# Moving routing chains behind another group of matrix products, and a scatter's wait behind a skipped block

### What is the reference?

```python
# 1. linear attention with decay, 8 heads of 48
state = alpha[:, :, t, :, None] * state + einsum('bhd,bhe->bhde', k[:, :, t], v[:, :, t])
y[:, :, t] = einsum('bhd,bhde->bhe', q[:, :, t], state)
# 2. mixer: over tokens, then over channels
u = x + (relu(x.T @ w_tok1) @ w_tok2).T
x = u + relu(u @ w_ch1) @ w_ch2
# 3. one of 8 experts for each token, chosen in token order
logits = x @ w_gate;  local_gate = sigmoid(x @ w_local)
e = argmax(logits[s]) if s == 0 or local_gate[s] < 0.5 else the expert of token s-1
p = softmax(logits[s])
out[s] = p[e] * (relu(x[s] @ w1[e]) @ w2[e])
```

### What does the change do?

- The steps TS, TC and T of chunk 0 leave the token mix (U) and stand behind the third S1 group of the first half block of `c0` (chunk 2, first block); its M stands behind the sixth group. 
- Chunk 1: the logits move half a block later in `c0`, TS, TC and T to behind the third S1 group of `c1`, M behind its sixth; the V steps follow.
- Chunk 2: TS and TC stay behind the second S1 group of `c`, T moves behind the third; M moves from behind the fourth group to behind the sixth.
- The first twelve E steps, which all stood in `c1`, are spread: four in `c0`, eight in `c1`.
- GpSimd no longer waits for the landing of its last scatter before it looks whether the last block is skipped; it waits behind the block (and at the head of the block, if that runs).

```diff
-    steps += [u[0], v0[0], u[1], v0[1]] + turned(0) + [u[2], v0[2]] + u[3:5] + [("M", 0)] + u[5:]
+    steps += [u[0], v0[0], u[1], v0[1], u[2], v0[2]] + u[3:]
...
-    behind(c0, 0, l1[0])
-    behind(c0, 1, l1[1])
-    behind(c0, 2, *l1[2:])
-    behind(c0, 5, *turned(1))
-    behind(c0, 6, v1[0])
-    behind(c0, 7, v1[1])
-    behind(c0, 8, v1[2], ("M", 1))
     pieces = [("E", e, c) for e in range(EARLY) for c in range(N_SPLIT)]
-    for n in range(N_SPLIT):
-        behind(c1, n, pieces.pop(0))
+    for x, after in ((c0, (0, 1, 9, 11)), (c1, (0, 1, 4, 6, 7, 9, 10, 11))):
+        for n in after:
+            behind(x, n, pieces.pop(0))
+    behind(c0, 2, *turned(0))
+    behind(c0, 5, ("M", 0))
+    behind(c0, 6, l1[0])
+    behind(c0, 7, l1[1])
+    behind(c0, 8, *l1[2:])
+    behind(c0, 11, v1[0])
+    behind(c1, 0, v1[1])
+    behind(c1, 1, v1[2])
+    behind(c1, 2, *turned(1))
+    behind(c1, 5, ("M", 1))
     steps += c0 + c1
...
     behind(c, 0, *l2)
-    behind(c, 1, v2[0], *turned(2))
-    behind(c, 2, v2[1])
-    behind(c, 3, ("M", 2))
+    behind(c, 1, v2[0], ("TS", 2), ("TC", 2))
+    behind(c, 2, v2[1], ("T", 2))
     behind(c, 4, v2[2])
+    behind(c, 5, ("M", 2))
...
-            def scatter(q, h):
+            def scatter(q, h, landed=True):
...
-                pool.wait_ge(scattered, (2 * q + h + 1) * 16)
+                if landed:
+                    pool.wait_ge(scattered, (2 * q + h + 1) * 16)
...
-                scatter(q, 1)
+                scatter(q, 1, landed=q < E - 1)
...
                     used.enter_context(pool.If(owners[o] < E))
+                    if o == 0:
+                        pool.wait_ge(scattered, 2 * E * 16)
                     meta(E + o)
                     scatter(E + o, 0)
                     scatter(E + o, 1)
+            pool.wait_ge(scattered, 2 * E * 16)
```

### Where does the old version spend its time?

One profiled execution on the slowest core, in us unless ns is written; L12 is line 12 of the kernel. 1 busy time (PEld: TensorE's weight loads), 2 busy tenths in 40 slices (PEclk: granted clock), 3 DMA queues, 4 the chain that ended last, 5 costly groups with the idle time before them and its releaser, 6 DMA issues.

```text
span 458.0 us, 7580 instructions
## 1 busy us (share of the span) xinstructions
PE 435.7 (95%) x2980; PEld 419.8 (92%) x2980; DVE 271.5 (59%) x529; ACT 164.0 (36%) x323; POOL 75.1 (16%) x96
## 2 busy tenths in 40 slices
PE   4999899999999999999999998999999999999993
PEld 3998889999999989989899997988899999999993
DVE  6878743647548263273659785466366585585620
ACT  2223253232323211152437532235165374474420
POOL 3014130020303000202222200203101112202101
PEclk9999999999999999999999999999999999999998
DMA  9999404934352202951050200243678677541001
GB/s 147 209 229 188 75 18 137 278 53 125 49 136 24 100 2 69 396 190 53 1 155 2 103 1 1 81 144 94 203 262 259 228 244 270 175 165 62 17 15 36
DMA packets 76136, 57.23 MB, mean 125 GB/s; under 512 B 52402, under 2 KB 71630, under 8 KB 76096
## 3 DMA queue, kind: packets, MB, share of 16 engines
q1 hardware_dynamic: 72864, 49.98, 41.6%
q0 software_dynamic: 1792, 4.73, 2.8%
q10 hardware_dynamic: 1440, 1.98, 1.3%
HBM read 48.79 MB, written 8.68 MB: 125 GB/s over the span
## 4 chain that ended last, share of the span: by engine, by line
PE 83%; DVE 7%; DMA 3%; issue 2%; ACT 1%; POOL 1%; SPq 1%; ACTq 0%; DVEq 0%; POOLq 0%
PE bank L1223 22%; PE bank L1225 21%; PE bank L1224 21%; PE bank L1369 4%; PE bank L1338 3%; PE bank L1318 3%; PE bank L1365 2%; PE bank L1354 2%; PE bank L1456 2%; DMA xg<-sorted_rows 1%; DMA qb<-in_q 1%; PE bank L1413 1%; PE bank L1237 1%; PE bank L1330 1%; DVE route_sb L1124 1%
## 5 line engine op out<-in xcount | busy, mean ns | idle before, releaser
L978 DVE TENSOR_TENSOR expert_lo<-expert_raw,expert_hi 128x512 fp32r<-128x512 f32 x96 | 63.6, 699 | 1.6 <-ACT expert_hi L901 1.6
L1077 DVE SCALAR_TENSOR_TENSOR hc_lo<-bank,hc_hi 128x384 fp32r<-128x384 f32 x48 | 26.6, 555 | 44.3 <-ACT hc_hi L855 44.2
L1223 PE MATMUL bank<-hc_hi,wc_hi 128*128 128x384 f32 x144 | 49.7, 345 | 2.1 <-DVE hc_lo L1077 2.1
L855 ACT ACTIVATE hc_hi<-bank 128x384 fp32r<-128x384 f32 x48 | 23.6, 492 | 77.7 <-PE bank L1225 77.4
L1223 PE MATMUL bank<-ut_hi,wc_hi 128*128 128x384 f32 x144 | 49.8, 346 | 1.0 <-DVE vt L1086 1.0
L1225 PE MATMUL bank<-hc_hi,wc_lo 128*128 128x384 f32 x144 | 48.8, 339 | 0.0
L1224 PE MATMUL bank<-hc_lo,wc_hi 128*128 128x384 f32 x144 | 48.7, 338 | 0.0
L1225 PE MATMUL bank<-ut_hi,wc_lo 128*128 128x384 f32 x144 | 48.3, 336 | 0.0
L1224 PE MATMUL bank<-ut_lo,wc_hi 128*128 128x384 f32 x144 | 48.2, 335 | 0.0
L1086 DVE TENSOR_TENSOR vt<-bank,vt 128x384 f32<-128x384 f32 x48 | 26.1, 553 | 30.2 <-PE bank L1225 30.0
L1223 PE MATMUL bank<-expert_hi,hT_hi 128*128 128x384 f32 x128 | 43.8, 342 | 0.2 <-DVE hT_lo L1049 0.2
(11 more groups left out here) (178 smaller groups left out, 989.8 us busy)
## 6 DMA issues: line engine op xcount, KB each, us to landing
expert_raw<-in_moe_w SPq DMA_DIRECT2D x16, 1536.0 KB, 7.1
route_sb<-in_moe_w_ch SPq DMA_DIRECT2D x10, 576.0 KB, 5.2
raw_late<-in_moe_w_ch SPq DMA_DIRECT2D x6, 576.0 KB, 4.7
sorted_rows<-yrow SPq DMA_DIRECT2D x16, 193.0 KB, 4.1
ab<-in_alpha SPq DMA_DIRECT2D x12, 192.0 KB, 5.2
kb<-in_k SPq DMA_DIRECT2D x12, 192.0 KB, 5.1
qb<-in_q SPq DMA_DIRECT2D x12, 192.0 KB, 5.0
vb<-in_v SPq DMA_DIRECT2D x12, 192.0 KB, 4.5
```

The costliest lines, as they stand in the source:

```text
L855: a.activation(hc[0][:, s[3], :], src[:, 0:TW], ACT.Relu).then_inc(mix_hi, 1)
L978: ins = d.tensor_tensor(lo, whole, hi.bitcast(F32), ALU.subtract)
L1077: ins = d.scalar_tensor_tensor(lo, src, 0.0, hi.bitcast(F32), ALU.max, ALU.subtract)
L1223: mm(dst, left[0], right[0], start=start, stop=False)
```

### How fast was the old version?

| what | value |
|---|---|
| median time | 459.76 us |
| the profiled execution's own time | 459.86 us |
| its span | 458.0 us |
| TensorE busy | 435.7 us (95%) |
| VectorE busy | 271.5 us (59%) |
| ScalarE busy | 164.0 us (36%) |
| GpSimd busy | 75.1 us (16%) |
| chain that ended last | TensorE 83%, VectorE 7%, DMA 3% |

### What was predicted before the run?

TensorE, busy 95% of the span, was taken to set the time: 5.7 us returned less 1.8 added gives 3.9; 459.76 - 3.9 - 0.4 (tail) = 455.5 us, with 453.2 to 458.4 holding it 8 times in 10.

### Did it help?

Run time stayed within half a per cent, up by 0.46%.

The changed kernel takes 463.46 us (median of 19 runs, 460.6 to 469.89); the kernel before, run beside it, 460.78 us (19 runs, 458.62 to 465.15). The ratio is 1.0046, with a 95% interval of 1.0025 to 1.0067; it is not the quotient of the two medians, because three runs of the changed kernel that fell in a slower state (468.0 to 469.89 us) are left out of it. So the change makes the kernel slower by about 0.5%, where 455.5 us was forecast. The profiled executions have spans of 460.5 and 458.0 us.

What follows compares the result with a forecast made beforehand.

Steps and rivals of the forecast that it cites:

- the price of the new place for the chains of chunks 0 and 1: Behind the third group, chains run beside second-layer groups: 0.2 us of TensorE wait each for chunks 0 and 1.
- The order of banks and drains behind the chain: For chunks 0 and 1, banks come round so VectorE's next drain is wanted about when the chain ends; 0.2 us each.
- The length of the chain: On VectorE, from first scan at 278.92 to the split at 282.54 in the trace before: about 3.6 us.
- TensorE's three old waits: TensorE's waits for splits behind chains, 2.1, 1.0 and 0.9 us; with 1.65 us of clock, at most 5.7 us returns.
- its new wait behind the drain: Chunk 2: third second-layer group waits for the first's drain, behind the chain; 1.4 us, thought too short to lower the clock.
- the 3.9 us forecast for them: Net gain in TensorE's waits and clock around the chains: 5.7 us returned less 1.8 us of new waits.
- The rival that was named: VectorE, splitting four expert pieces, drains late after chains 0 and 1: 1.8 us slower, near 461.5 us; slower given 0.05.
- The tail: At the kernel's end, GpSimd's skip after the last scatter's landing moves under its flight: some 0.4 us saved.

### Why was the prediction wrong?

**The main cause.** The changed kernel is 0.5% slower, where 0.9% faster was forecast. The change put two routing chains (those of the first two chunks of tokens) right ahead of the step that rounds the next block's weights, and GpSimd's part of that step, a subtraction of 2.68 us that reads SBUF, then runs at the same moment as the chain's second scan on VectorE. The scan, both of whose inputs lie in SBUF, hardly advances until the subtraction ends: it takes 3.3 us instead of 1.0 and ends about 0.8 us after the subtraction. TensorE waits 1.52 us for each chain, and after each it runs for some microseconds at the lower level of its clock (the granted clock averages 0.58 and 0.67 over 4 us), 1.7 us lost. That is 2 x 3.2 = 6.4 us, and as much came back when GpSimd's two subtractions were cut to 64 of 1152 columns with everything else in place: the four half blocks of TensorE's program that hold the two chains went from 50.24 to 43.80 us, and the kernel took 456.61 us beside 461.72 us before the change, a ratio of 0.9893 where the change itself has 1.0046.

The Trainium skill, "SBUF — State Buffer", section "Who interferes with whom", says that a VectorE instruction with two SBUF inputs contends with a GpSimd instruction that reads SBUF. The same page of the Trainium skill, section "Summary: rules for kernel authors", says of this pair that the second one to issue blocks fully until the first finishes. The traces of the scans agree. In the kernel before, with one subtraction delayed until it ran beside a chain, the scan with one input in PSUM stayed at 1.00 us wholly beside the subtraction, and the one with both in SBUF took 2.31 us and made TensorE wait 2.33 us instead of 1.0. In all three collisions with a scan the subtraction is recorded first, and the scan ended 0.8 us after it.

**The step that failed** is the price of the new place for the chains of chunks 0 and 1, forecast as 0.2 us of wait each with no loss of clock; it measured 3.2 us each (1.52 us of wait and 1.7 us of clock). The order of banks and drains behind the chain was right: with the subtraction cut, TensorE did not wait there at all. The length of the chain was not: 3.6 us were read from a place where GpSimd is idle, and in the new place the chain takes 5.95 us. An instruction's duration was taken as its own property, and the question which other engine works at that moment was asked only for TensorE and VectorE.

The trace of the kernel before had the warning, in VectorE's and GpSimd's timeline: the split of an expert piece (L978), once alone and once beside the subtraction (L726), where TensorE did not wait for it.

```profile
240.37 0.69 DVE L978 TENSOR_TENSOR expert_lo<-expert_raw,expert_hi 128x512 fp32r<-128x512 f32 x1
241.48 2.69 POOL L726 TENSOR_TENSOR wc_lo<-raw_late,wc_hi 128x1152 fp32r<-128x1152 f32 x1 [7.18 <-ACT wc_hi L837]
...
242.41 2.30 DVE L978 TENSOR_TENSOR expert_lo<-expert_raw,expert_hi 128x512 fp32r<-128x512 f32 x1
```

**What held.** TensorE's three old waits behind the chains (2.1, 1.0 and 0.9 us) went away. Chunk 2's stretch, where no subtraction runs, became 2.58 us shorter; its new wait behind the drain was forecast as 1.4 us and measured 0.88, and the clock stayed up. With the subtraction cut, TensorE's stretches that hold the chains and their new places took 78.81 us instead of 83.84, so 5.0 us came back, more than the 3.9 us forecast for them. Without the collision the forecast of 0.9% faster would have been near: the run with the short subtraction, which also leaves out some of GpSimd's work, is 1.1% faster than the kernel before (four runs, 95% interval 0.4 to 1.75%).

**The rival that was named** (drains come too late after two chains, 461.5 us) had the right symptom, nearly the right price (7.5 us for two chains, against 6.4 measured) and the wrong reason. It blamed the expert pieces beside the chain. VectorE was idle for 0.36 us right before the split ahead of chunk 0's chain, and with all pieces in place and the subtraction cut the waits were gone.

**The tail** (GpSimd's look at the skipped block, moved under the last scatter's flight) was forecast at 0.4 us and gave almost nothing: from the start of the last scatter to the end of the span the trace has 458.0 - 452.34 = 5.66 us before and 460.5 - 454.91 = 5.59 us after.

**What stays open.** TensorE's stretches from the token mix to the chain of chunk 2 account for 85.26 - 83.84 = 1.4 of the 2.5 us between the two profiled spans. The rest lies outside the stretches of the two collisions. Further on, from the first product of the expert stage to the first one behind the last chunk's routing transposes, the same products take 5.34 us in the changed kernel (304.13 to 309.47) and 3.76 before (302.44 to 306.20): 1.6 us more, at a granted clock of 0.66 from 304 to 308 us, with no wait of TensorE just ahead of it. Some 0.8 us of this is made up again by the end of the trace, about half of it in the flight of the next-to-last scatter (3.50 us instead of 3.88). With the subtraction cut this stretch took 3.75 us at full clock, and with the whole subtraction moved 5.30 us at a lowered one, so traces of the changed order show both; what decides it was not isolated.

### What carries over to other kernels?

Before an instruction is moved, look at what every engine does at its new moment, GpSimd included, and at where its operands lie: a VectorE instruction that reads two SBUF operands cannot be priced beside a GpSimd instruction that reads SBUF by its time alone. Look for instructions of one form whose durations differ within a trace; such an outlier can name a neighbour that it should not be placed beside, as the one long split did here. Moving the GpSimd instruction away is a remedy only if its new place has no such partner either: with the two whole subtractions moved behind the scatters the kernel took 459.61 us (ratio 0.9958), because one of them hit an expert split (3.90 us instead of 0.7) and 4.17 us of the 6.4 us were lost again.

### What was not expected of the hardware?

- The held instruction does not have to come second in the records. With the subtraction moved, the expert split is shown from 246.35, 0.66 us ahead of the subtraction's start at 247.01, and still ends at 250.25, 0.57 us after its end. The Trainium skill, "SBUF — State Buffer", section "SBUF: two separate sides", says that whichever of the two starts first gets the shared pair of ports for its whole instruction. This record does not show that order; GpSimd's times are rough in the profile, so it does not refute it either.
- The length of one wait does not tell whether the clock falls. A wait of 2.11 us in the kernel before was followed by a stretch at the lower level, and so was a pair of 1.03 and 0.49 us in the changed kernel; a wait of 2.33 us in the old order with the subtraction delayed was not, the granted clock staying at 1.00 in the four microseconds behind it. Single waits of 0.88 to 1.0 us were not followed by a fall.
